# Two products of one weight tile in one matmul of 512 columns, with the halves added by VectorE

## The edit

In groups 1 to 5, up units 0 to 16 change; unit 17, the down units and group 0 stay. x_hi and x_lo lie side by side in one tile, x_both. For each weight tile one matmul with w_hi takes 512 moving columns, x_hi and x_lo, into the two halves of a bank; a second with w_lo takes the 256 columns of x_hi and is accumulated in the second half. VectorE adds the two halves of a bank by one reduction over pairs, to h_a, h_b or h_c, and takes the maxima from these; ScalarE no longer copies h_a in these units. A bank is free once it has been summed. In the first down unit of every group the wait for h_lo moves behind the two matmuls that use h_hi alone. Some small tiles move in memory; these hunks are left out.

```diff
@@ -141,8 +141,8 @@
         assert max(at["top"], at["v_all"]) <= ATTENTION + 4 * SET
 
         at["top"] = at["block"] = ATTENTION + 4 * SET
-        x_hi = place("x_hi", [P, XS, KD, GT], F32R)
-        x_lo = place("x_lo", [P, XS, KD, GT], F32R)
+        x_both = place("x_both", [P, 2, XS, KD, GT], F32R)
+        x_hi, x_lo = x_both[:, 0], x_both[:, 1]
         h_hi = place("h_hi", [P, KF, GT], F32R)
         h_lo = place("h_lo", [P, KF, GT], F32R)
         r_hi = place("r_hi", [P, KD, P], F32R, "block")
...
@@ -353,7 +355,7 @@
         x_hi_done, x_lo_done = sem("x_hi_done"), sem("x_lo_done")
         unit_done = sem("unit_done")
         h_a_done, h_ab_done, h_done = sem("h_a_done"), sem("h_ab_done"), sem("h_done")
-        bank_read = (h_a_done, h_ab_done, h_done)
+        h_b_summed, h_c_summed = sem("h_b_summed"), sem("h_c_summed")
         h_hi_done, h_lo_done = sem("h_hi_done"), sem("h_lo_done")
         y_done = sem("y_done")
         wo_t_in, gate_part_done, gate_part_copied = sem("wo_t_in"), sem("gate_part_done"), sem("gate_part_copied")
...
@@ -402,6 +404,7 @@
         ALL_UP, UP_FIRST, UP_REST = range(3 * KD), range(4), range(4, 3 * KD)
 
         FIRST = PPB
+        HALVES_FROM = 1
         CUTS = (2, 5, 8, 11, 14, 16, 20)
         FIRST_CUTS = (0, 2, 4, 6, 9, 11, 14, 16, 20)
         KEY_MAX = {2 * PPB + i: PPB + i for i in range(PPB)}
...
@@ -435,9 +438,21 @@
             if n > 0:
                 eng.wait_ge(s, n)
 
+        def in_halves(gr, n):
+
+            return gr >= HALVES_FROM and n < UPS - 1
+
         def ring_of(gr, n):
 
             return ps_ring[(UNITS * gr + n) % len(ps_ring)]
+
+        def nth_b(gr, f):
+
+            return KF * (gr - HALVES_FROM) + f + 1
+
+        def nth_c(gr, f):
+
+            return (KF - 1) * (gr - HALVES_FROM) + f + 1
 
         HIGH_AT = {1: 4, 2: 5, 3: 6, 4: 7, 6: 8, 5: 9, 7: 10}
         HIGH_BEHIND = {0: 1, 2: 2, 4: 3, 6: 4, 8: 6, 10: 5, 13: 7}
...
@@ -696,7 +711,15 @@
                 if before >= 0:
                     gr, n = before // UNITS, before % UNITS
                     if n < UPS:
-                        pe.wait_ge(bank_read[n % 3], KF * gr + n // 3 + 1)
+                        f, w = n // 3, n % 3
+                        if w == 0:
+                            pe.wait_ge(h_a_done, KF * gr + f + 1)
+                        elif not in_halves(gr, n):
+                            pe.wait_ge((h_ab_done, h_done)[w - 1], KF * gr + f + 1)
+                        elif w == 1:
+                            pe.wait_ge(h_b_summed, nth_b(gr, f))
+                        else:
+                            pe.wait_ge(h_c_summed, nth_c(gr, f))
                     else:
                         pe.wait_ge(y_done, DOWNS * gr + n - UPS + 1)
 
...
@@ -733,6 +756,15 @@
                 if gr == 0 and n % 3 == 0:
                     weights_split(f)
                 bank_free(gr, n)
+                if in_halves(gr, n):
+                    both = ring_of(gr, n)[:, 0:2 * GT].rearrange("p (a n) -> p a n", a=2)
+                    for k in range(KD):
+                        at_k = slice((w * KD + k) * P, (w * KD + k + 1) * P)
+                        pe.matmul(both, w_hi[:, f, at_k], x_both[:, :, gr % XS, k, :], start=k == 0, stop=False)
+                        mm = pe.matmul(both[:, 1], w_lo[:, f, at_k], x_hi[:, gr % XS, k, :],
+                                       start=False, stop=k == KD - 1)
+                    mm.then_inc(unit_done, 1)
+                    return
                 i = 0
                 for k in range(KD):
                     for a, c in MM3:
...
@@ -755,8 +787,9 @@
                         weights_split(KF + k // 3)
                     if d == 0:
                         pe.wait_ge(h_hi_done, KF * gr + k + 1)
-                        pe.wait_ge(h_lo_done, KF * gr + k + 1)
                     for a, c in MM3:
+                        if d == 0 and a == 1:
+                            pe.wait_ge(h_lo_done, KF * gr + k + 1)
                         mm = pe.matmul(ring_of(gr, UPS + d)[:, 0:n_], h_parts[a][:, k, t * P:(t + 1) * P],
                                        (wo_hi, wo_lo)[c][:, k, a_:a_ + n_], start=i == 0, stop=i == 3 * KF - 1)
                         i += 1
...
@@ -1031,12 +1064,12 @@
                     gate_partial((n - 15) // 2)
                 if gr == 0 and n == UPS:
                     gate_rows_high()
-                if n < UPS and n % 3 == 0:
+                if n < UPS and n % 3 == 0 and not in_halves(gr, n):
                     at_least(act, h_ab_done, KF * gr + f)
                     act.wait_ge(unit_done, UNITS * gr + n + 1)
                     act.copy(h_a[:], ring_of(gr, n)[:, 0:GT]).then_inc(h_a_done, 1)
-                    if f >= 1:
-                        hidden_hi(gr, f - 1)
+                if n < UPS and n % 3 == 0 and f >= 1:
+                    hidden_hi(gr, f - 1)
                 if gr == 0 and n in HIGH_BEHIND:
                     weights_high(HIGH_BEHIND[n])
                 if n == UPS:
...
@@ -1249,8 +1282,35 @@
                 if g == STEPS - 1:
                     early_choice()
 
+            def sum_halves(gr, n, to):
+
+                dve.wait_ge(unit_done, UNITS * gr + n + 1)
+                return dve.tensor_reduce(to[:], ring_of(gr, n)[:, 0:2 * GT].rearrange("p (a n) -> p n a", a=2), AX.X,
+                                         ALU.add)
+
+            def unit_in_halves(gr, n):
+                f, w = n // 3, n % 3
+                if w == 0:
+                    sum_halves(gr, n, h_a).then_inc(h_a_done, 1)
+                if w == 1:
+                    sum_halves(gr, n, h_b).then_inc(h_b_summed, 1)
+                    dve.wait_ge(h_a_done, KF * gr + f + 1)
+                    dve.wait_ge(h_b_summed, nth_b(gr, f))
+                    at_least(dve, h_lo_done, KF * gr + max(f - 1, 0))
+                    dve.tensor_tensor(h_m[f % 2][:], h_a[:], h_b[:], ALU.max).then_inc(h_ab_done, 1)
+                if w == 2:
+                    sum_halves(gr, n, h_c).then_inc(h_c_summed, 1)
+                    dve.wait_ge(h_ab_done, KF * gr + f + 1)
+                    dve.wait_ge(h_c_summed, nth_c(gr, f))
+                    dve.tensor_tensor(h_m[f % 2][:], h_m[f % 2][:], h_c[:], ALU.max).then_inc(h_done, 1)
+                    if f >= 1:
+                        hidden_lo(gr, f - 1)
+
             def unit(gr, n):
                 f = n // 3
+                if in_halves(gr, n):
+                    unit_in_halves(gr, n)
+                    return
                 if n < UPS and n % 3 == 1:
                     dve.wait_ge(h_a_done, KF * gr + f + 1)
                     dve.wait_ge(unit_done, UNITS * gr + n + 1)
```

More of the change, by code:

```diff
@@ L158, in program @@
         h_a = place("h_a", [P, GT])
+        h_c = place("h_c", [P, GT])
         h_m = [place(f"h_m{i}", [P, GT]) for i in range(2)]
@@ L164, in program @@
         wo_t += [place(f"wo_t{i}", [P, FHALF]) for i in range(6, 2 * KD)]
+        at["h_b"] = at["top"]
         gate_part = place("gate_part", [P, FHALF])
+        h_b = place("h_b", [P, GT], F32, "h_b")
         EARLY_END = at["top"]
@@ L169, in program @@
         rows = place("rows", [P, DM])
-        gate_now = place("gate_now", [P, 1])
         index_now = place("index_now", [P, 1], I32)
@@ L179, in program @@
         lower8 = place("lower8", [P, NE, NE])
-        row1 = place("row1", [P, 1])
+        columns = place("columns", [P, 2 + EB])
+        row1, gate_now, a_slot_gate = columns[:, 0:1], columns[:, 1:2], columns[:, 2:2 + EB]
         place_of = place("place_of", [P, NT, 2])
@@ L228, in program @@
         a_slot_gate2 = place("a_slot_gate2", [P, EB], F32, "early_b")
-        a_slot_gate = place("a_slot_gate", [P, EB])
-        assert at["early_a"] <= EARLY_END and at["early_b"] <= R_LO + 4 * DM, at
+        assert at["early_a"] <= EARLY_END - 4 * FHALF and at["early_b"] <= R_LO + 4 * DM, at
         at["tables"] = TABLES
```

## What the kernel has to compute

```python
def _moe_ref(x, w1, w2, w3, w_out) -> np.ndarray:
    h = np.maximum(np.maximum(x @ w1, x @ w2), x @ w3)
    return (h @ w_out).astype(np.float32)

def reference(**kwargs):
    ...
    attn_out = _attn_ref(**attn_kwargs)            # block-sparse attention, 2 x 8 heads, 768 x 64
    B, H, S, D = attn_out.shape
    x = np.ascontiguousarray(attn_out.transpose(0, 2, 1, 3)).reshape(B * S, H * D)   # 1536 x 512
    x = _moe_ref(x=x, **moe_kwargs)                # d_ff 768: the stage of the change
    return _moe2_ref(x=x, **moe2_kwargs)           # 8 experts, top 1, d_ff 1024, with a skip test
```

## Baseline

| what | value |
|---|---|
| median of 3 executions | 459.39 us (458.14 to 459.68) |
| the profiled execution's own time | 458.44 us |
| its span in the profile | 456.6 us |
| TensorE (PE) busy | 436.7 us, 96% |
| weight loads (PEld) busy | 388.9 us, 85% |
| VectorE (DVE) busy | 221.4 us, 48% |
| ScalarE (ACT) busy | 175.3 us, 38% |
| GpSimd (POOL) busy | 75.9 us, 17% |
| chain that ended last: PE, DVE, issue, ACT | 91%, 3%, 2%, 2% |
| granted TensorE clock, mean | 0.996 |

### Its profile

One profiled execution on the slowest core, in us unless ns is written; L12 is line 12 of the kernel. 1 busy time (PEld: TensorE's weight loads), 2 busy tenths in 40 slices (PEclk: granted clock), 3 DMA queues, 4 the chain that ended last, 5 costly groups with the idle time before them and its releaser, 6 DMA issues.

```text
span 456.6 us, 10572 instructions
## 1 busy us (share of the span) xinstructions
PE 436.7 (96%) x3578; PEld 388.9 (85%) x3579; DVE 221.4 (48%) x554; ACT 175.3 (38%) x470; POOL 75.9 (17%) x81
## 2 busy tenths in 40 slices
PE   1799999999999999999999999999999999999994
PEld 1589899999999999999999998788887888877773
DVE  4879843473444244434225666752222222274762
ACT  4778624442433333334222543222222222453641
POOL 0313733330011000000000100211111111111111
PEclk9999999999999999999999999999999999999998
DMA  8999503611311031120015512481111010117400
GB/s 273 352 316 352 168 26 112 221 32 30 122 30 30 30 127 43 27 97 1 0 60 210 219 46 71 142 320 47 46 46 44 25 32 37 41 46 250 161 0 3
DMA packets 22483, 48.34 MB, mean 106 GB/s; under 512 B 3900, under 2 KB 8764, under 8 KB 22448
## 3 DMA queue, kind: packets, MB, share of 16 engines
q1 hardware_dynamic: 20048, 41.62, 26.9%
q0 software_dynamic: 2400, 6.24, 4.1%
HBM read 39.51 MB, written 9.96 MB: 108 GB/s over the span
## 4 chain that ended last, share of the span: by engine, by line
PE 91%; DVE 3%; issue 2%; ACT 2%; DVEq 1%; DMA 1%; POOL 0%; POOLq 0%; SPq 0%
PE bank L739 33%; PE pair L847 14%; PE bank L837 12%; PE bank L760 11%; PE pair L826 4%; PE bank L811 4%; PE pair L612 3%; PE bank L659 3%; PE bank L798 3%; PE bank L644 2%; PE pair L792 1%; DMA k_all<-k_all_dram 1%; DVE probs L1190 1%; ACT probs L960 1%; ACT w_hi L996 1%
## 5 line engine op out<-in xcount | busy, mean ns | idle before, releaser
L739 PE MATMUL bank<-x_hi,w_hi 128*128 128x256 f32 x432 | 125.5, 291 | 0.9 <-DVE x_lo L1214 0.3
L739 PE MATMUL bank<-x_lo,w_hi 128*128 128x256 f32 x432 | 121.9, 282 | 0.0
L739 PE MATMUL bank<-x_hi,w_lo 128*128 128x256 f32 x432 | 121.8, 282 | 0.0
L739 PEld LDWEIGHTS bank<-x_hi,w_hi 128*128 128x128 f32 x432 | 81.7, 189 | 3.8 <-issue 2.2
L739 PEld LDWEIGHTS bank<-x_hi,w_lo 128*128 128x128 f32 x432 | 81.7, 189 | 0.0
L739 PEld LDWEIGHTS bank<-x_lo,w_hi 128*128 128x128 f32 x432 | 81.5, 189 | 0.0
L1705 POOL TENSOR_TENSOR probs<-probs,rowinv 128x480 f32<-128x480 f32 x24 | 25.3, 1056 | 174.6 <-DVE rowinv L1209 174.6
L1431 DVE TENSOR_TENSOR u_lo<-bank,u_hi 128x512 fp32r<-128x512 f32 x28 | 19.3, 691 | 63.6 <-ACT u_hi L1063 63.6
L1746 POOL DMA_INDIRECT rows<-x_rows,index_next x16 | 16.7, 1041 | 174.6 <-DVE index_next L1436 121.4
L1067 ACT ACTIVATE up<-bank 128x512 f32<-128x512 f32 x28 | 16.8, 599 | 72.9 <-PE bank L837 56.1
L1258 DVE TENSOR_TENSOR h_m<-h_a,bank 128x256 f32<-128x256 f32 x36 | 15.1, 420 | 55.8 <-PE bank L739 46.4
(11 more groups left out here) (239 smaller groups left out, 792.6 us busy)
## 6 DMA issues: line engine op xcount, KB each, us to landing
e_raw<-experts_dram SPq DMA_DIRECT2D x24, 512.0 KB, 7.9
v_w<-v_dram SPq DMA_DIRECT2D x24, 192.0 KB, 2.9
w_raw<-ffn_w_dram SPq DMA_DIRECT2D x5, 768.0 KB, 10.7
k_all<-k_all_dram SPq DMA_DIRECT2D x8, 400.0 KB, 4.3
q_t<-q_dram SPq DMA_DIRECT2D x24, 128.0 KB, 3.5
x_rows<-y_rows SPq DMA_DIRECT2D x12, 256.0 KB, 2.9
out_dram<-y_rows SPq DMA_DIRECT2D x12, 256.0 KB, 2.9
v_nat<-v_nat_dram SPq DMA_DIRECT2D x3, 512.0 KB, 6.3
```

Of the source, the lines that this page charges most:

```text
L739: mm = pe.matmul(ring_of(gr, n)[:, 0:GT], w_parts[a][:, f, (w * KD + k) * P:(w * KD + k + 1) * P], x_parts[c][:, gr % XS, k, :], start=i = ...
```

## A guess before measuring

TensorE's matmul stream was taken to set the pace: 459.4 - 2.8 (merging) + 2.0 (last group's waits) + 0.2 (waits in groups 1 to 4) = 458.8 us, 8 in 10 between 456.3 and 461.6.

## Timing with the edit

The kernel now needs 0.85% more time.

| | before | after |
|---|---|---|
| median of 9 executions | 459.24 us (457.73 to 459.68) | 462.55 us (461.01 to 463.86) |
| ratio | | 1.0085, 95% interval 1.0069 to 1.0102 |
| span of the profiled execution | 456.6 us | 462.0 us |
| TensorE busy | 436.7 us | 438.2 us |
| VectorE busy | 221.4 us | 279.3 us |

What follows compares the result with a forecast made beforehand.

Steps and rivals of the forecast that it cites:

- merging saves 8 ns per weight tile, 2.8 us in all: Groups 1 to 5, TensorE: a tile costs 230 + 119 ns instead of 3 x 119; 340 x 8 ns = 2.8 us saved.
- VectorE needs about 3.1 us per hidden tile: Changed units: three sums, two maxima and the low half take about 3.1 us instead of 1.0, against 4.2 of matmuls.
- the last group gives 2.0 us back: Last group: VectorE falls behind; TensorE waits 0.6 us for places, 0.2 for banks, 1.2 for the last h_lo.
- the single waits that were priced: Last group, TensorE: about 0.6 us for the places, 0.2 for banks, 1.2 for the last h_lo at the first down unit.
- in groups 1 to 4 the sums fit beside the softmax, with 0.2 us of waits in all: Groups 1 to 4: VectorE has room for the sums and three banks bridge bursts; 0.2 us of TensorE waits.
- The strongest way to the other side: Attention: every fourth bank or so 0.2 us late; last group loses 3 us; 462 us. Slower by over 0.3%: chance 0.19.

Runs made afterwards that it cites:

- its base: The kernel before with only the wait for h_lo in the first down unit moved later: 457.97 us against 458.33 before, ratio 0.9992.

## Looking back

### Why the prediction was wrong

The prediction was 458.8 us, 0.1% below before, with 8 in 10 between 456.3 and 461.6; measured was a ratio of 1.0085, and 462.55 us, beyond the upper end.

The main cause: the sums give VectorE 58 us more work (221.4 to 279.3 busy us of the whole kernel), and in two places it cannot do that work in time. From the second group of tokens to the first expert block, the kernel before took 203.5 us, a kernel with the merged matmuls but without the sums 200.2, and the kernel with the whole change 207.6: merging saves 3.2 us and the sums cost 7.4: 4.0 at the end of group 1, 3.1 in the last group and 0.3 elsewhere.

- That merging saves 8 ns per weight tile, 2.8 us in all: right. Matmuls of 512 and 256 columns follow each other 0.23 and 0.12 us apart, as read from before. The kernel with merged matmuls and no sums took 454.85 us, 3.1 less than its base, and splitting them again with the sums kept cost 2.8 us, by ratios with an uncertainty of some 1.5 us; in groups 2 to 4, where nothing waits, it cost 1.7 us for 204 tiles, again 8 ns.
- That VectorE needs about 3.1 us per hidden tile: right where GpSimd is quiet. An independent operation starts 0.60 us after a sum, a maximum that needs the sum 0.78 us after it; with 0.34 us for each maximum and the low half that is 3.2 us. Beside an elementwise operation of GpSimd, though, a maximum or a low half with both inputs in SBUF lasted 1.0 to 1.1 us in groups 1 to 3 instead of 0.42, and no term held this.
- That the last group gives 2.0 us back: right in mechanism, too small. It takes 38.9 us instead of 36.5, and 35.8 with the merged matmuls and no sums: 2.4 us net, 3.1 for the sums. With the last group left as it was, it took 36.5 again. Moving the wait for the places away left the group at 38.9 us: the single waits that were priced are places where one shortage shows. The profile lists no idle time of VectorE from 246.5 us to the end of the group, and between 246 and 272 us it is busy for 24.19 us of 26.
- That in groups 1 to 4 the sums fit beside the softmax, with 0.2 us of waits in all: this is the step that failed, for group 1, where it cost 4.0 us. It was read from 28.19 busy us of 70, a mean over 100 to 170 us, which starts near the end of group 1. Groups 2 to 4 fit indeed (124.7 to 123.1 us, nearly the whole saving and no wait). But in the steps of group 1 VectorE also computes the key maxima, 0.94 us in each of four steps, and prepares the routing, 1.1 us in one: in the last three of them it was busy for 5.28 of 10, 5.20 of 10 and 7.11 of 12 us before, and for 9.02, 9.57 and 11.40 after. Its queue came out 2.2 us late at the first down unit. With that preparation four steps later the wait was 0.84 us; with only 6 of the group's 17 units changed there was none. Within the 2.2 us, 0.7 is one low half that lasted 1.10 us instead of 0.42 beside GpSimd's multiplication, and of the 0.84 us again 0.7; that share is read from the traces and was not tested by a run.
- What no term held either: the half clock. After standing still for 2.2 us TensorE ran at a granted clock of 0.50, which is the lower of its two levels, 1.2 instead of 2.4 GHz, for about 3.4 us. By the rows this costs 1.5 us: one execution of another kernel had the same wait and kept its clock, and was 1.5 us shorter in that stretch. After waits of 0.84 and 1.0 us the clock stayed up. Nor did every execution of the kernel after have it: one of the nine, at 461.12 us, had a mean granted clock of 0.998, where 3.4 us at 0.50 would alone bring it to 0.996. The Trainium skill, in "TensorE: Matmul & The Clock Gate", "HAM oscillation — how this bites in real kernels", tells of waits for data after which TensorE starts its next matmuls at the lower clock. The trace agrees in part: the lower clock came, but only after 0.8 us at the full one, and the same wait does not always bring it.
- The strongest way to the other side had been put as VectorE being a little late at every fourth bank in the attention. The time was right, 462 us, and so were the 3 us in the last group (3.1). But not the manner in the attention: no wait for a bank is listed there, and the loss came in one lump at the end of one group. The change adds 26% to the work of the engine that is second in busy time, and that was weighed too lightly.

Net of the saving, the end of group 1 costs 3.8 us and the last group 2.4; the rest saves 2.1; together 4.1 us in the profiled execution, where the ratio says 3.9. With the change only where VectorE has room, and ScalarE taking half of the sum in the last group, the kernel took 456.80 us, 0.28% less than before. That the change in groups 2 to 4 alone showed no gain in the total (458.23 against 458.33 us), though those groups were 1.6 us shorter, has one part that stays open: its expert blocks took 1.2 us longer, without a cause that was found.

### What to carry to other kernels

When work is moved to an engine that is half idle, its busy time has to be read step by step, with what else that engine does in just those steps: a mean over 70 us hid three steps in which hardly any room was left. How long that engine's new operations take has to be read beside the other engines too: a maximum with both inputs in SBUF took 1.06 us beside GpSimd and 0.42 alone. A queue that falls behind is paid where the next engine needs its last result, and here a wait of 2.2 us on TensorE cost two thirds as much again, 1.5 us, at the lower clock behind it. A change by parts of the loop, groups with room and groups without, shows in few runs where it pays.

### What the runs showed of the hardware

- Matmuls with a weight load each follow one another at 119 ns for 256 columns and 230 ns for 512. The fixed part is 8 ns per matmul by this pair (2 x 119 - 230); both lie above columns / 2.4 GHz, by 12 and 17 ns. The Trainium skill, in "TensorE: Matmul & The Clock Gate", "Back-to-back issue gap", gives columns / 2.4 + 2.5 ns for the isolated gap, which it sets apart from streams with a weight load for each matmul. An estimate by that figure would have merging save 2.5 ns per weight tile, 0.9 us in all. The measurement, 2.8 to 3.1 us, decides.
- A reduction over pairs that reads 512 elements from a bank, 256 apart, lasts 0.66 to 0.69 us, about the same as a subtraction that reads 512 from a bank and writes 512 (0.69 us): that it writes only half as many did not make it shorter.
- A VectorE operation of 256 elements with both inputs in SBUF lasts 0.42 us, and 0.62 to 1.30 us where an elementwise operation of GpSimd runs beside it (10 of 91 in the kernel after). With one input in a bank it stays at 0.42 us beside the same operations (9 maxima in the kernel after), and the sums stay at 0.66 to 0.69 us (22 of them).
- After 2.2 us without matmuls TensorE resumed at full clock for about 0.8 us and only then fell to 0.50. Of five profiled executions of kernels with a wait of 2.0 to 2.2 us there, four showed a half clock, which came 0.3, 0.4, 0.8 and 1.3 us after TensorE resumed, and one did not.
